# The hand-over from attention to a Fourier stage: folds, stores and loads placed earlier, additions and norming a round sooner

**Profiler page.** The page is one execution under the profiler, slowest core; times in us unless marked ns, Lnnn a source line. Parts: engine busy times, 40 slices in busy tenths (PEclk is TensorE's granted clock), DMA queues, the critical chain, the costliest instruction groups (busy, mean ns, idle before and its releaser), DMA issues.

```text
span 967.3 us, 48214 instructions
## 1 busy us (share of the span) xinstructions
PE 929.4 (96%) x21324; PEld 892.2 (92%) x21324; DVE 496.7 (51%) x930; ACT 348.4 (36%) x756; POOL 300.9 (31%) x354
## 2 busy tenths in 40 slices
PE   6899999999999968999999999999999999999998
PEld 4798888898888868999999999999999999999998
DVE  4476767676767649763344433337733223322322
ACT  3466655566655624431222211132322112212210
POOL 6466565656565533964000000029400000000000
PEclk9999999999999989999999999999999999999999
DMA  5368566678666432223000000002000000000000
GB/s 167 112 187 280 189 193 200 205 217 269 205 215 202 144 107 72 83 63 101 1 0 0 0 0 0 0 0 83 14 1 22 21 0 27 14 20 14 7 20 20
DMA packets 47936, 84.01 MB, mean 87 GB/s; under 512 B 5936, under 2 KB 27440, under 8 KB 47888
## 3 DMA queue, kind: packets, MB, share of 16 engines
q1 hardware_dynamic: 46272, 79.28, 25.9%
q0 software_dynamic: 880, 3.69, 1.2%
q10 hardware_dynamic: 736, 0.48, 0.2%
HBM read 67.69 MB, written 7.86 MB: 78 GB/s over the span
## 4 chain that ended last, share of the span: by engine, by line
PE 87%; issue 3%; DVE 3%; POOL 2%; ACT 1%; SPq 1%; DMA 1%; DVEq 0%; POOLq 0%; ACTq 0%
PE d_bank L1490 14%; PE d_bank L1504 13%; PE pp L481 11%; PE c_bank L1504 11%; PE c_bank L1490 11%; PE pr L481 9%; PE ps L481 4%; POOL at L260 2%; PE t_bank L1639 2%; PE t_bank L1626 2%; PE f_bank L1218 2%; PE ps L677 1%; PE ps L537 1%; PE c_pre L1474 1%; PE d_pre L1474 1%
## 5 line engine op out<-in xcount | busy, mean ns | idle before, releaser
L1406 ACT ACTIVATE d_h_hi<-d_bank 128x384 fp32r<-128x384 f32 x96 | 47.1, 491 | 197.3 <-PE d_bank L1490 197.3
L1443 DVE SCALAR_TENSOR_TENSOR d_h_lo<-d_bank,d_h_hi 128x384 fp32r<-128x384 f32 x96 | 53.4, 557 | 72.1 <-ACT d_h_hi L1406 72.1
L1406 ACT ACTIVATE c_h_hi<-c_bank 128x384 fp32r<-128x384 f32 x80 | 37.4, 489 | 143.9 <-PE c_bank L1490 143.9
L1504 PE MATMUL d_bank<-w_lo,d_h_hi 128*128 128x320 f32 x288 | 89.0, 309 | 0.0
L1504 PE MATMUL d_bank<-w_hi,d_h_lo 128*128 128x320 f32 x288 | 89.0, 309 | 0.0
L1504 PE MATMUL d_bank<-w_hi,d_h_hi 128*128 128x320 f32 x288 | 89.0, 309 | 0.0
L1504 PE MATMUL c_bank<-w_hi,c_h_hi 128*128 128x320 f32 x240 | 74.8, 312 | 0.0
L1504 PE MATMUL c_bank<-w_hi,c_h_lo 128*128 128x320 f32 x240 | 74.2, 309 | 0.0
L1504 PE MATMUL c_bank<-w_lo,c_h_hi 128*128 128x320 f32 x240 | 74.1, 309 | 0.0
L1455 DVE TENSOR_TENSOR d_o<-d_bank,u_all 128x320 f32<-128x320 f32 x24 | 11.8, 492 | 111.0 <-PE d_bank L1504 111.0
L1528 POOL TENSOR_TENSOR t_x_lo<-u_all,t_x_hi 128x320 fp32r<-128x320 f32 x6 | 5.1, 881 | 190.1 <-ACT t_x_hi L1523 190.1
(11 more groups left out here) (259 smaller groups left out, 2740.5 us busy)
## 6 DMA issues: line engine op xcount, KB each, us to landing
e_raw<-in_e SPq DMA_DIRECT2D x72, 256.0 KB, 4.3
r_raw<-in_c SPq DMA_DIRECT2D x24, 768.0 KB, 4.3
tok<-tok_of SPq DMA_DIRECT2D x24, 320.0 KB, 2.7
e_raw<-in_e SPq DMA_DIRECT2D x24, 260.5 KB, 4.0
va<-in_c SPq DMA_DIRECT2D x24, 160.0 KB, 2.5
vb<-in_c SPq DMA_DIRECT2D x23, 160.0 KB, 2.7
attention_out<-yout SPq DMA_DIRECT2D x92, 40.0 KB, 1.9
stage<-in_moe_w_ch POOLq DMA_DIRECT2D x4, 640.0 KB, 4.5
```

The costliest lines, as they stand in the source:

```text
L1406: nc.scalar.activation(h_hi[:, m, :], bank[m % 4][:, 0:TW], ACT.Relu).then_inc(h_hi_done, 1)
L1443: nc.vector.scalar_tensor_tensor(h_lo[:, m, :], bank[m % 4][:, 0:TW], 0.0, h_hi[:, m, :].bitcast(F32), ALU.max, ALU.subtract).then_inc(h_l ...
L1504: last = nc.tensor.matmul(bank[4 + t % 2][:, 0:E], lhs, rhs, start=(m == 0 and i == 0), stop=(m == NM - 1 and i == 2))
```

**Starting point.**

| | us |
|---|---|
| median of 3 runs | 968.19 (967.44 to 968.31) |
| the profiled execution: its own time | 969.15 |
| the profiled execution: its span | 967.3 |
| last product of attention (`y_b`) starts, in the span | 358.25 |
| `y_b` ends and the first Fourier product starts | 359.44 |
| second product of the first batch ends, third batch's first product starts | 387.40 |
| first product of the MLP starts | 426.09 |

**Computes.**

```python
# attention: a recurrent state of 40x40 per batch and head, 768 steps
for t in range(S):
    y[:, :, t] = einsum('bhd,bhde->bhe', rt, state)
    Sa = einsum('bhde,bhe->bhd', state, at)
    state = state * wt - einsum(Sa, bt) + einsum(vt, kt)
x = y.transpose(0, 2, 1, 3).reshape(4, 768, 320)
# first block: x + Re(FFT over tokens and channels), normed, MLP with relu
u = x + real(fft(fft(x, axis=1), axis=2))
x = u + relu(norm(u) @ w_ch1) @ w_ch2
# second block: token MLP, then channel MLP, both with residual
u = x + (relu(x^T @ w_tok1) @ w_tok2)^T
out = u + relu(u @ w_ch1b) @ w_ch2b
```

**Modification.** Seven edits, all between the last windows of attention and the start of the first MLP:

- SP issues `cp`, the copy `tok<-tok_of` that `y_k` reads, ahead of the store of the group before.
- On DVE the result `y` of the last group but one comes right behind that group's `xt`; it was computed at `y`'s own place, behind `u` of the last group.
- On DVE the folds of piece 0 stand behind the last `n8`, its `rest` behind that `y`; piece 1's folds and piece 2's `tokens_folded` stand between the last `rv` and the last `ru`; piece 1's `rest` and half of piece 2's channel folds stand behind the last `ru`. All of piece 0 stood behind the last `ru`, all else behind the last `y`.
- On ACT the heads of piece 0 and the store of the last group but one stand behind the last `res3`; they stood at the end, the store first.
- `first` moves to another class unchanged; the order of PE's products stays. The banks `pr`, `ps0` and `ps1` live on into the Fourier stage, and `second` keeps four banks of its own.
- Two of a batch's six `add` stand ahead of the next fold's second half (`BESIDE = 2`).
- `norm.statistics`, the factors and the norming of the first rows stand among the additions of the third batch, and `norm.root` ahead of the last `turned`; they stood behind all additions of the third batch.

```diff
-ORDER_SP = [("store", -5), ("cp", -4), ("vb", -4), ...
+ORDER_SP = [("cp", -4), ("store", -5), ("vb", -4), ...
@@ ACT, attention
+                if name == "res3" and n == NG - 1:
+                    for eo in (0, 1):
+                        early.head(act, 0, eo)
+                    act.wait_ge(done["y"], NG - 1)
+                    store(act, NG - 2, 1)
...
         windows(ORDER_ACT, run, empty)
-        act.wait_ge(done["y"], NG - 1)
-        store(act, NG - 2, 1)
-        for eo in (0, 1):
-            early.head(act, 0, eo)
         early.head(act, 1, 0)
@@ DVE, attention
-                if name == "ru" and n == NG - 1:
-                    early.tokens_folded(dve, 0)
-                    for eo in (0, 1):
-                        early.channels_folded(dve, 0, eo)
-                    for eo in (0, 1):
-                        early.rest(dve, 0, eo)
...
+            if name == "y" and n != NG - 2:
+                result(n)
+            if name == "n8" and n == NG - 1:
+                early.tokens_folded(dve, 0)
+                for eo in (0, 1):
+                    early.channels_folded(dve, 0, eo)
+            if name == "xt" and n == NG - 2:
+                result(n)
+                for eo in (0, 1):
+                    early.rest(dve, 0, eo)
+            if name == "rv" and n == NG - 1:
+                early.tokens_folded(dve, 1)
+                for eo in (0, 1):
+                    early.channels_folded(dve, 1, eo)
+                early.tokens_folded(dve, 2)
+            if name == "ru" and n == NG - 1:
+                for eo in (0, 1):
+                    early.rest(dve, 1, eo)
+                early.channels_folded(dve, 2, 0)
 
         windows(ORDER_DVE, run, empty)
-        early.tokens_folded(dve, 1)
-        for eo in (0, 1):
-            early.channels_folded(dve, 1, eo)
@@ ACT, Fourier
+                if b == B - 1:
+                    norm.root(act, 0)
                 turned(b)
-            norm.root(act, 0)
@@ DVE, Fourier
             for eo in (0, 1):
-                early.rest(dve, 1, eo)
-            early.tokens_folded(dve, piece(1))
-            for eo in (0, 1):
-                early.channels_folded(dve, piece(1), eo)
+                if eo:
+                    early.channels_folded(dve, piece(1), eo)
                 pair_rest(0, eo)
                 last_rest(0, eo)
                 early.rest(dve, piece(1), eo)
...
                     if b < B - 1:
+                        if eo:
+                            for n in range(BESIDE):
+                                add(b - 1, n)
                         early.channels_folded(dve, piece(b + 1), eo)
-                for n in range(NU):
+                for n in range(BESIDE if b < B - 1 else 0, NU):
                     add(b - 1, n)
-                    if b < B - 1 and n % 2:
-                        if n < 4:
-                            early.rest(dve, piece(b + 1), n // 2)
-            dve.wait_ge(added, NU)
-            norm.statistics(dve, 0, rows)
-            norm.scale(dve, 0, 0, rows)
+                    if b < B - 1 and n in (2, 3):
+                        early.rest(dve, piece(b + 1), n - 2)
+                    if b == B - 1 and n == 0:
+                        dve.wait_ge(added, NU)
+                        norm.statistics(dve, 0, rows)
+                    if b == B - 1 and n == 3:
+                        norm.factors(dve, 0)
+                    if b == B - 1 and n >= 4:
+                        norm.row(dve, 0, rows, n - 4)
             for n in range(NU):
                 add(B - 1, n)
+                if n == 0:
+                    norm.row(dve, 0, rows, 2)
```

More of the change, by code:

```diff
@@ L27 @@
 NE, NTOK = 2, 3
-ORDER_SP = [("store", -5), ("cp", -4), ("vb", -4), ("va", -2), ("e", 0), ("rr", -3)]
+ORDER_SP = [("cp", -4), ("store", -5), ("vb", -4), ("va", -2), ("e", 0), ("rr", -3)]
 ORDER_DVE = [("du2", -3), ("m1", -2), ("xt", -4), ("u", -3), ("xs", -2), ("y", -4), ("m2", -2), ("n8", -2), ("suff", 0), ("aa", -1),
@@ L102, in attention @@
     spare = [sb(f"spare{i}", [1, 32]) for i in range(3)]
-    pr = ctx.enter_context(nc.psum_tensor("pr", [P, 2, 512], F32))
+    pr, singles = early.pr, early.singles
     pairs = [ctx.enter_context(nc.psum_tensor(f"pp{i}", [P, 2, 512], F32)) for i in range(2)]
-    singles = [ctx.enter_context(nc.psum_tensor(f"ps{i}", [P, 512], F32)) for i in range(2)]
     bank = {name: (pairs if pair else singles)[i] for name, (pair, i) in BANKS.items()}
@@ L377, in empty, with result @@
             nc.vector.memset(spare[1][0:1, k:k + 1], 0.0).then_inc(ready[name], 1)
+        def result(n):
+            passed(dve, "y_b", n + 1)
+            dve.wait_ge(done["tokd"], n + 1)
+            if n >= 2:
+                dve.wait_ge(stored[n % 2], NSTORE * (n // 2))
+            nc.vector.tensor_tensor(yout[n % 2][:, :, :, :], pair_heads("y_s"), by_pair(tokd[n % NTOK]), ALU.mult).then_inc(done["y"], 1)
         def run(name, n):
@@ L926, with __init__ @@
 class FourierOperands:
-    def __init__(self, nc, sb, sem, given, fold_hi):
+    def __init__(self, nc, sb, sem, given, fold_hi, pr, singles):
+        self.pr, self.singles = pr, singles
         HT = S // 2 // P
@@ L939, in __init__ @@
         self.fold_hi_done, self.fold_lo_done = sem("f_fold_hi_done"), sem("f_fold_lo_done")
+        self.filled_first = sem("f_filled_first")
         self.pieces = [(0, 0, HT - 1), (0, HT - 1, HT)] + [(b, 0, HT) for b in range(1, B)]
@@ L989, in rest, with pair_bank, last_bank, columns @@
                                      ALU.subtract).then_inc(self.fold_lo_done, 1)
+    def pair_bank(self, eo):
+        return (self.singles[0][:, :] if eo else self.pr[:, 0, :]).rearrange("p (c n) -> p c n", c=2)
+    def last_bank(self, eo):
+        return self.singles[1][:, :] if eo else self.pr[:, 1, :]
+    def columns(self, eo):
+        n = (SE, SO)[eo]
+        return n, eo * 2 * SE, slice(eo, eo + 2 * n - 1, 2)
+    def first(self, pe, i, eo, spent=None):
+        _, t0, t1 = self.pieces[i]
+        n, c0, _ = self.columns(eo)
+        ab, last_bank = self.pair_bank(eo), self.last_bank(eo)
+        parts = [[(ab[:, 0, 0:n], CHANNELS["a"], slice(c0, c0 + n)), (ab[:, 1, 0:n], CHANNELS["b"], slice(c0 + n, c0 + 2 * n))],
+                 [(last_bank[0:KR, 0:2 * n], CHANNELS["c"], slice(c0, c0 + 2 * n))]]
+        for unit, groups in enumerate(parts):
+            if spent:
+                pe.wait_ge(*spent(eo, unit))
+            if unit == 0:
+                pe.wait_ge(self.fold_hi_done, self.count(i, eo))
+            for k, (out, ch, c) in enumerate(groups):
+                for t in range(t0, t1):
+                    self.nc.tensor.matmul(out, self.fold_hi[:, eo, t, ch], self.tok_hi[:, t, c], start=(t == 0 and k == 0), stop=False, skip_group_check=True)
+                    self.nc.tensor.matmul(out, self.fold_hi[:, eo, t, ch], self.tok_lo[:, t, c], start=False, stop=False, skip_group_check=True)
+            if unit == 0:
+                pe.wait_ge(self.fold_lo_done, self.count(i, eo))
+            for out, ch, c in groups:
+                for t in range(t0, t1):
+                    last = self.nc.tensor.matmul(out, self.fold_lo[:, eo, t, ch], self.tok_hi[:, t, c], start=False, stop=(t == self.HT - 1), skip_group_check=True)
+            if t1 == self.HT:
+                last.then_inc(self.filled_first, 1)
 class Spectrum:
@@ L1014, in fourier @@
         HT = HS // P
-        tok_hi, tok_lo, fold_hi, fold_lo = early.tok_hi, early.tok_lo, early.fold_hi, early.fold_lo
-        fold_hi_done, fold_lo_done = early.fold_hi_done, early.fold_lo_done
         m_hi, m_lo = sb("m_hi", [P, 2, E1], F32R), sb("m_lo", [P, 2, E1], F32R)
@@ L1021, in fourier @@
         prefetch = Prefetch(nc, sem, given.stage, w_jobs)
-        bank = [ctx.enter_context(nc.psum_tensor(f"f_bank{i}", [P, 512], F32)) for i in range(8)]
-        FIRST_BANKS, SECOND_BANKS, START_BANKS = (0, 1, 6, 7), (2, 3, 4, 5), (0, 1, 6)
+        bank = [ctx.enter_context(nc.psum_tensor(f"f_bank{i}", [P, 512], F32)) for i in range(4)]
+        start_bank = (early.pr[:, 0, :], early.pr[:, 1, :], early.singles[0][:, :])
         tab_hi, tab_lo = sem("tab_hi"), sem("tab_lo")
-        filled_first, filled = sem("filled_first"), sem("filled")
+        filled_first, filled = early.filled_first, sem("filled")
         hi_done, lo_done, back_done = sem("hi_done"), sem("lo_done"), sem("back_done")
@@ L1031, in fourier @@
         NU = len(UNITS)
[L1033 to L1041, removed]
+        BESIDE = 2
+        columns = early.columns
+        pair_bank, last_bank = early.pair_bank, early.last_bank
         def first_count(b, eo, last):
@@ L1052, in unit_bank @@
         def unit_bank(b, n):
-            return bank[SECOND_BANKS[(NU * b + n) % 4]]
+            return bank[(NU * b + n) % 4]
         @block.sync
@@ L1111, in _ @@
                         fold_head(b + 1, eo)
+                if b == B - 1:
+                    norm.root(act, 0)
                 turned(b)
```

(40 more changed lines are left out.)

**Outcome.** Change in run time: +0.44%.

The changed kernel takes 972.18 us (median of 6 runs, 971.52 to 973.07) beside 968.25 us for the kernel before (6 runs): ratio 1.0044, interval 1.0033 to 1.0054. It is slower by some 4 us. Its profiled execution took 973.07 us, with a span of 971.2 us.

What follows compares the result with a forecast made beforehand. PE, busy for 96% of the span, was taken to set the end, with three waits before the first MLP to win from. The sum was 968.2 + 1.0 - 2.8 - 0.9 = 965.5 us, between 962.5 and 968.2.

Steps and rivals of the forecast that it cites:

- the loss put down for attention's drain: Attention's drain: the gain from the earlier copy is not kept, Fourier products begin about 1.2 us later; loss 1.0 us.
- some 4 us of folds ahead of `ru_t`: DVE between last `rv` and last `ru`: folds of 0.88 + 4 x 0.32 + 2.22 us move `ru_t` from 355.8 to about 359.7.
- its way to the slower side: Piece 1's reloaded tile lands some 3 us after the last `rv`, holds `ru`, PE's clock falls: 969.5 us; slower given 0.11.
- The copy's wait: PE's 1.3 us wait before `y_k` for the copy of `tok`: issued ahead of the store, it lands in time; gain not kept.
- The Fourier stage: Between attention's drain and the first MLP: gains of 2.8 us at the first batch's first addition and 0.9 us at the normed rows.
- the first addition: First batch, Fourier stage: 2.0 us wait shrinks to 0.3, lower clock's 1.7 us goes, 0.6 us lost on a fold; gain 2.8 us.
- the norm: PE's 0.9 us wait for the normed rows goes, since the norm is done a round sooner; gain 0.9 us.
- the new wait for the low half of the next fold: Fourier stage, after two additions are put forward: the low half of the next fold comes a little late, costing 0.6 us.

**Why the prediction was wrong.**

The forecast was 965.5 us, faster, with a range of 962.5 to 968.2; 972.18 us was measured beside 968.25 us, slower by 0.44%.

**The main cause of the loss is the place of the last `ru` on DVE, behind the reload and the folds of pieces 1 and 2.** Its result `ru_t`, which attention's last product reads, started 5.9 us behind the end of `rv_t`, the masking before it: 1.4 us were a wait for the tile stored and loaded back, the rest the folds. PE waited 4.3 us for it. With `ru` put ahead of these folds and nothing else changed, the kernel took 0.9973 of the time before and not 1.0044: 6.9 us, more than the whole loss. In the traces 4.4 us of it are an earlier start of the Fourier products, and 1.9 us a clock that is up again sooner. Whether the reload or the folds weigh more, no run separates.

**The step of the forecast that failed is the loss put down for attention's drain, 1.0 us; the drain's edits cost some 7.4 us** (with only the Fourier edits the kernel took 0.9968 of the time before, with all of them 1.0044). The forecast had the right mechanism, some 4 us of folds ahead of `ru_t`, and these folds took 4.5 us, 0.5 us of it a wait of DVE for its own last fold. But it started them at once, and from the time at which `rv_t` ended before, as if nothing ahead of them had moved. Its own starts of `y_b`, attention's last product (358.25 before, 359.7 expected), are 1.45 us apart, and it wrote 1.2 and then 1.0. Counted from a copy on ACT near 338 us that both kernels reach alike, the last `rv_t` ended 3.4 us later than before (20.8 us behind the copy, not 17.4), `ru_t` ended at 27.3 us where the forecast comes to 21.9, and the first Fourier product came 6.8 us later than before, not 1.2.

In the kernel before, GpSimd splits the token tables while DVE stands idle ahead of `rv_t` (start us, us, line, operation; in brackets the idle time before):

```profile
340.01 5.39 POOL L949 TENSOR_TENSOR f_tok_lo<-stage,f_tok_hi 128x772 fp32r<-128x772 f32 x3
342.08 0.69 DVE L423 TENSOR_TENSOR rv_t<-pp,masks 128x512 f32<-128x512 f32 x1 [3.97 <-PE pp L481]
```

Three terms were left out:

- The folds of piece 0 behind the last `n8` were given no cost at all, since DVE is idle there in the kernel before (3.97 us ahead of 342.08). GpSimd isn't: it splits the token tables from 337.67 to 345.40. Beside that work a fold of 0.49 us took 2.1 us and all of them 9.6 instead of 3.2, and the two maskings that feed PE waited behind them. With GpSimd's split put behind the folds the kernel took 1.0004 (0.9991 to 1.0017) of the time before: some 4 us, the difference to 1.0044, are this collision, and the last `rv_t` ended 18.3 us behind the copy and not 20.8. But the first Fourier product still came 3.8 us later than before, and PE still waited 4.7 us for `ru_t`.
- `u` of the last group stands behind the result and the rest of piece 0 now, and PE waited 1.8 us for it. In the two kernels in which the folds kept their 3.2 us this wait did not appear, so it follows from the collision: there the result and the rest were done before PE reached the product that `u` reads.
- The reload held DVE for 1.4 us. The forecast named this as its way to the slower side, with 969.5 us, and gave it too little: the tile landed 1.4 us behind the end of `rv_t` and not 3, but on top of the other two. The clock did fall during the wait, as it said, yet that cost nothing against the kernel before, whose first Fourier products ran at the lower level too.

**The copy's wait was judged rightly.** With the copy issued ahead of the store, PE no longer waits 1.3 us for it, and the gain was not kept. No run changes the copy alone.

**The Fourier stage was judged rightly, a little high.** The forecast gave it 2.8 us for the first addition and 0.9 us for the norm. With only these edits the kernel took 0.9968 (0.9957 to 0.9978), 3.1 us less; the waits for the first addition and for the normed rows are gone, the granted clock from 380 to 390 us is 1.00 and no longer 0.83, and the new wait for the low half of the next fold, put at 0.6 us, is 0.7 us.

So the balance is: the drain's edits cost some 7.4 us, the Fourier edits give 3.1 us back, and 4.3 us of loss are left. None of the moved work was too dear for the drain; with both faults of order mended, the same change takes 0.9929 (0.9905 to 0.9954) of the time before.

**What to carry to other kernels.**

Idle time of one engine is room for more work only if nothing short that another engine waits for stands behind that work in the queue, and if the work does not compete with what a third engine does at that time. Before putting a fold or a copy into a gap, list the engines that are busy in the same stretch and read what the same instruction takes beside them elsewhere in the trace: the kernel before already had a fold of 0.65 us that took 1.30 us beside GpSimd's subtractions `w_lo`.

```profile
382.06 1.30 DVE L978 TENSOR_TENSOR f_fold<-raw 128x477 f32<-128x477 f32 x1
```

When work is moved ahead in a queue, shift every start that follows by what stands before it, and count a load that it waits for as part of its length.

**What the runs showed of the hardware.**

**DVE beside GpSimd.** In the changed kernel GpSimd's own timeline over the folds reads:

```profile
338.05 3.56 POOL L959 CAST f_tok_hi<-stage 128x772 fp32r<-128x772 f32 x3
341.58 6.09 POOL L962 TENSOR_TENSOR f_tok_lo<-stage,f_tok_hi 128x772 fp32r<-128x772 f32 x3
```

With the folds out of the way, both took less:

```profile
341.45 2.38 POOL L960 CAST f_tok_hi<-stage 128x772 fp32r<-128x772 f32 x3 [3.52 <-DVE f_fold L992]
343.79 5.40 POOL L963 TENSOR_TENSOR f_tok_lo<-stage,f_tok_hi 128x772 fp32r<-128x772 f32 x3
```

The three subtractions start at 341.58, 343.60 and 345.65, and a fold starts some 0.3 us behind each of them and takes 2.1 us, about the length of one subtraction (6.09 / 3 = 2.03), while `rv_t`, one of whose inputs lies in PSUM, took 0.69 us beside the same subtractions in the kernel before (at 342.08, within 340.01 to 345.40), as it does alone. The Trainium skill, "SBUF — State Buffer", section "Who interferes with whom", says that a DVE instruction with two inputs in SBUF contends with a GpSimd instruction that reads SBUF, and that a DVE instruction with at most one SBUF input outside its two-port modes does not. The trace agrees in both points: 2.1 us against 0.49 us for a fold, whose two inputs lie in SBUF, and 0.69 us for `rv_t` in both cases. Of DVE's two-port modes the same section says that whoever issues first holds the shared ports for its whole instruction and the other is blocked; the folds, which step with GpSimd's subtractions, look the same here.

**An issue wait that hides.** PE stood 3.7 us without a releaser in the kernel before, up to the product `pr<-res_b,minv` at 351.11. With only the Fourier edits it stood 2.9 us at the same product, with the split behind the folds 4.1 us, with both orders mended 3.9 us. Where PE had waited for `rv_t` shortly before (4.6 and 3.8 us), it was under 0.6 us. So taking away the wait for `rv_t` alone gave little at that place. Within each of the four long gaps the trace has one packet of 16 KB on the DMA queue for instructions (in the kernel before from 348.5 to 349.4), and PE goes on 1.5 to 1.7 us behind its end. That PE waits for its instructions there would fit this, but no run tests it.

**The clock.** In the changed kernel the granted clock fell from 1.00 to 0.50 during the 4.3 us wait for `ru_t` (1.00 from 363 to 364, 0.65 from 364 to 365, 0.50 from 365) and stayed there until about 371 us, through products without a gap. In the kernel before it was at 0.50 from 358 to 364 us, behind a wait of only 1.3 us, so the longer wait brought no lower clock for the Fourier products than the short one. With `ru` ahead of the folds the clock was at 0.50 from 348 to 361 us, during the last products of attention, and at 1.00 from 362 us on: the products that take 0.41 us at the lower level took 0.27 us. From the first Fourier product to the first product of `second` it took 17.5 us before, 17.2 us in the changed kernel and 15.3 us with `ru` ahead of the folds. Each of these is read from one profiled execution.
